# The general-path flag taken from all batches' scans, and two steps of the first batch moved off VectorE

**Profiler page.** How to read it: one execution, slowest core, us unless ns; L and a number is a source line. 1 busy time by engine, 2 the same in 40 slices (tenths; PEclk the granted TensorE clock), 3 DMA queues, 4 the chain that set the end, 5 groups by cost and what they waited for, 6 DMA issues and landing times.

```text
span 721.1 us, 13261 instructions
## 1 busy us (share of the span) xinstructions
PE 684.0 (95%) x5346; PEld 657.0 (91%) x5346; DVE 429.6 (60%) x700; ACT 298.2 (41%) x470; POOL 212.3 (29%) x267
## 2 busy tenths in 40 slices
PE   4787899989999999999999999998999999999998
PEld 3675889979999989999989999998999999999998
DVE  5986657784566765577753457555563464465324
ACT  5773374632465634454611314343432333333311
POOL 1028936531023550041000000064424442442320
PEclk9998899999999999999999999999999999999999
DMA  7798465653015553024036550231023004004001
GB/s 142 153 220 254 58 85 93 85 74 62 24 19 83 77 85 60 12 41 81 13 52 113 91 97 12 77 121 55 12 73 104 23 33 132 23 12 129 4 0 66
DMA packets 183614, 53.20 MB, mean 74 GB/s; under 512 B 168592, under 2 KB 180368, under 8 KB 183264
## 3 DMA queue, kind: packets, MB, share of 16 engines
q1 hardware_dynamic: 176864, 42.10, 29.4%
q0 software_dynamic: 5824, 9.05, 5.6%
q10 hardware_dynamic: 864, 1.18, 0.5%
HBM read 42.86 MB, written 9.44 MB: 73 GB/s over the span
## 4 chain that ended last, share of the span: by engine, by line
PE 75%; DVE 15%; ACT 6%; issue 3%; DMA 0%; DVEq 0%; ACTq 0%; SPq 0%
PE bank L1252 19%; PE bank L1254 19%; PE bank L1253 19%; PE ring_both L1296 2%; PE ring_both L1431 2%; PE bank L1326 2%; DVE hl L1072 2%; PE ring_both L1252 2%; PE ring_both L1254 2%; PE ring_both L1253 2%; DVE scores L1013 2%; PE bank L1320 1%; DVE qkd L992 1%; PE ring_both L1374 1%; DVE qkd L998 1%
## 5 line engine op out<-in xcount | busy, mean ns | idle before, releaser
L475 POOL DMA_DIRECT2D qk_blk<-in_k_dram x128 | 74.0, 587 | 104.0 <-DVE qkd L992 103.4
L1252 PE MATMUL bank<-uth,w1h 128*128 128x384 f32 x288 | 101.5, 353 | 1.9 <-DVE utl L1060 1.3
L729 POOL TENSOR_TENSOR zf<-xa,sincos 128x384 f32<-128x384 f32 x48 | 47.8, 1017 | 180.3 <-ACT sincos L844 180.3
L1252 PE MATMUL bank<-w2h,hh 128*128 128x384 f32 x288 | 99.8, 346 | 0.0
L1253 PE MATMUL bank<-utl,w1h 128*128 128x384 f32 x288 | 99.3, 345 | 0.0
L1254 PE MATMUL bank<-uth,w1l 128*128 128x384 f32 x288 | 99.1, 344 | 0.0
L1253 PE MATMUL bank<-w2l,hh 128*128 128x384 f32 x288 | 97.1, 337 | 0.0
L1254 PE MATMUL bank<-w2h,hl 128*128 128x384 f32 x288 | 97.1, 337 | 0.0
L1072 DVE SCALAR_TENSOR_TENSOR hl<-bank,hh 128x384 fp32r<-128x384 f32 x96 | 52.8, 551 | 64.7 <-ACT hh L809 63.9
L809 ACT ACTIVATE hh<-bank 128x384 fp32r<-128x384 f32 x96 | 45.8, 488 | 94.9 <-PE bank L1254 94.9
L1252 PEld LDWEIGHTS bank<-uth,w1h 128*128 128x128 f32 x288 | 55.4, 192 | 3.7 <-issue 1.9
(11 more groups left out here) (166 smaller groups left out, 1612.1 us busy)
## 6 DMA issues: line engine op xcount, KB each, us to landing
v_in<-in_v_dram SPq DMA_DIRECT2D x24, 192.0 KB, 3.5
xa<-x_spill SPq DMA_DIRECT2D x24, 192.0 KB, 3.6
xr<-x_spill SPq DMA_DIRECT2D x24, 192.0 KB, 3.5
out_dram<-out_t SPq DMA_DIRECT2D x24, 192.0 KB, 1.9
gate_raw<-in_f_logit_dram SPq DMA_DIRECT2D x3, 1152.0 KB, 8.9
x_spill<-u_tile POOLq DMA_DIRECT2D x18, 192.0 KB, 2.4
w_raw<-in_moe_w_ch_dram SPq DMA_DIRECT2D x3, 768.0 KB, 15.7
f_blk<-in_f_logit_dram SPq DMA_DIRECT2D x72, 32.0 KB, 2.5
```

What stands on the lines that cost most here:

```text
L475: queue.dma_start(dst[32 * i:32 * i + 32, p, 8 * half:8 * half + 8, 0:wide], rows.rearrange("(j r) d -> r j d", r=32)).then_inc(loaded[hal ...
L729: ins = pool.tensor_tensor(zf[:, k % 2, i, :], xa[:, k % C, :], sincos[k % 2][:, i, :], ALU.mult)
L1252: pe.matmul(out_ap, wh, xh, start=start, stop=False)
```

**Starting point.**

| what | value |
|---|---|
| time, median of 3 runs (lowest to highest) | 723.15 us (719.98 to 724.52) |
| the profiled execution, its time / its span | 722.86 us / 721.1 us |
| PE busy | 684.0 us (95%) |
| DVE busy | 429.6 us (60%) |
| ACT busy | 298.2 us (41%) |
| POOL busy | 212.3 us (29%) |
| chain that ended last, by engine | PE 75%, DVE 15%, ACT 6%, issue 3% |
| DMA | 53.20 MB, of it 3 loads of gates at 1152 KB |

**Computes.**

```python
f = 1.0 / (1.0 + np.exp(-f_logit))
for t in range(S):                                   # gated linear attention
    state = f[:, :, t, :, None] * state + np.einsum('bhd,bhe->bhde', k[:, :, t], v[:, :, t])
    y[:, :, t] = np.einsum('bhd,bhde->bhe', q[:, :, t], state)
x = y.transpose(0, 2, 1, 3).reshape(B, S, H * D)
u = x + ((x.transpose(0, 2, 1) @ U) @ V).transpose(0, 2, 1)   # rank-32 token mixing
x = u + np.maximum(u @ w_ch1, 0.0) @ w_ch2           # MLP, 384 -> 1536 -> 384
theta = x @ w_theta
u = x + w_tok_r @ (x * np.cos(theta)) + w_tok_i @ (x * np.sin(theta))
out = u + np.maximum(u @ w_ch, 0.0)
```

**Change tried.** The early load of the gates of batches 1 to 3, their exponentials and their sums are gone. Instead each chunk of every batch copies its scan ends (one small VectorE copy), and the flag is made from all 24 chunks after the last batch's attention. All engines read it and branch once, in front of the last MLP; the general path, if taken, now repeats the MLPs of batches 0 to 2 too. In the first batch ScalarE instead of VectorE adds 1 to the gates' exponentials, and GpSimd instead of VectorE makes the first product of the Newton step. The first MLP weights are loaded earlier, and GpSimd clears the pads after splitting them. TensorE's wait for a lead step no longer goes through GpSimd (`x_ready`), and the ring buffer that held the gates comes free with ScalarE's exponential.

```diff
 # SyncE: order of the first loads
             load_f(0)
-            for c in range(C - 1):
-                load_f(c + 1)
+            for c in range(C):
+                if c + 1 < C:
+                    load_f(c + 1)
                 load_qkv(c)
-            load_gate(1)
-            load_qkv(C - 1)
-            load_gate(2)
...
-            load_gate(3)
-            for n in range(3):
+                if c < 3:
+                    continue
+                n = c - 3
                 sp.dma_start(w1_raw[:, n, :], w_ch1[n * P:(n + 1) * P, :]).then_inc(s_w1[n], 16)
 # GpSimd
+            for c in range(C):
+                pool.wait_ge(act_p, c + 1)
+                if c >= 2:
+                    pool.wait_ge(pe_y, c - 1)
+                pool.tensor_tensor(kd(c), decay(c), keep(c), ALU.mult).then_inc(pool_x, 1)
+                pool.wait_ge(pool_x, c + 1)
...
-                pool.wait_ge(act_x, C * b + C)
-                pool.sem_inc(x_ready, 1)
 # ScalarE
                     act.activation(decay(c), pairs(ring_r[r_number(0, step) % 2]), ACT.Exp, scale=-1.0
                                    ).then_inc(act_e, 1)
+                    act.wait_ge(act_e, C * a + c + 1)
+                    act.activation(decay(c), decay(c), ACT.Identity, bias=cap[:, 0, P:P + 1]
+                                   ).then_inc(act_one, 1)
...
-            def gate_exp_of(a):
-                act.wait_ge(s_gate[a - 1], 16)
-                act.activation(gate_exp[a - 1][:, :], gate_raw[a - 1][:, :], ACT.Exp, scale=-1.0
-                               ).then_inc(act_gate, 1)
 # VectorE
                 elif kind == "G":
                     n = C * a + c
-                    if later(a):
-                        dve.wait_ge(act_one, C * (a - 1) + c + 1)
-                    else:
-                        dve.wait_ge(act_e, n + 1)
-                        dve.tensor_scalar(decay(c), decay(c), 1.0, None, ALU.add).then_inc(dve_r, 1)
-                        dve.wait_ge(dve_r, r_done(a, "f", c))
+                    dve.wait_ge(act_one, n + 1)
...
                 elif kind == "N":
                     n = C * a + c
-                    dve.wait_ge(act_p, n + 1)
+                    dve.wait_ge(dve_g, n + 1)
+                    dve.tensor_copy(ends[:, n, :], gains[:, 3 + c % 2, :, P - 1]).then_inc(dve_ends, 1)
...
                     if a == 0:
-                        dve.tensor_copy(ends[:, c, :], gains[:, 3 + c % 2, :, P - 1]).then_inc(dve_ends, 1)
-                    if n >= 2:
+                        dve.wait_ge(pool_x, c + 1)
+                    else:
+                        dve.wait_ge(act_p, n + 1)
                         dve.wait_ge(pe_y, n - 1)
-                    dve.tensor_tensor(kd(c), decay(c), keep(c), ALU.mult).then_inc(dve_x, 1)
-                    dve.wait_ge(dve_x, n + 1)
+                        dve.tensor_tensor(kd(c), decay(c), keep(c), ALU.mult).then_inc(dve_x, 1)
+                        dve.wait_ge(dve_x, n - C + 1)
                     dve.scalar_tensor_tensor(keep(c), kd(c), 2.0, keep(c),
                                              ALU.subtract, ALU.mult, reverse0=True).then_inc(dve_k, 1)
 # TensorE
                     at = r_number(a, (fill, c))
-                    if at >= 2:
-                        pe.wait_ge(dve_r, at - 1)
+                    gates = [n for n in range(C) if R_FIRST["f", n] == at - 2]
+                    if gates:
+                        pe.wait_ge(act_e, gates[0] + 1)
+                    elif at >= 2:
+                        pe.wait_ge(dve_r, taken(at - 2))
...
-            def gate_sums(a):
-                pe.wait_ge(act_gate, a)
-                for t in range(RT * D // DM):
-                    ins = pe.matmul(ring_m[a - 1][0:RC, 0:DM], in_chunk[:, :], gate_exp[a - 1][:, t * DM:(t + 1) * DM],
-                                    start=(t == 0), stop=(t == RT * D // DM - 1))
-                ins.then_inc(pe_sum, 1)
```

More of the change, by code:

```diff
@@ L87 @@
     UP0 += [("up", 0, _f)] + (TAIL_AT[_f] if _f < len(TAIL_AT) else [])
+UP0_ALONE = [("up", 0, _f) for _f in range(KF)]
 DN = [[("dn", _j, _i, _part) for _i in range(TI) for _part in range(3)] for _j in range(2)]
@@ L161 @@
                                      + LEAD + TAIL)}
+AGAIN = {}
+for _b in range(B):
+    for _s in LEAD + (TAIL if _b < B - 1 else []):
+        AGAIN[_b, _s] = len(AGAIN)
 LEAD_HI = {s: n for n, s in enumerate(s for s in LEAD + TAIL if s[0] == "t" or s == ("h", 1))}
@@ L179, in r_done, with taken, r_taken @@
     return r_number(a - (c < 0), (fill, c % C)) + 1
+def taken(n):
+    return n + 1 - sum(fill[0] == "f" and at <= n for fill, at in R_FIRST.items())
+def r_taken(a, fill, c=None):
+    return taken(r_done(a, fill, c) - 1)
 def pair(a, c):
@@ L432, in program @@
             "dve_decay", "dve_excess", "dve_keep", "dve_ring_r", "dve_grown", "dve_state", "dve_ring_m"))
-        x_ready = sem("x_ready")
         s_x2 = [sem(f"x2_stored{n}") for n in range(C)]
         s_x2_last = [sem(f"x2_last_stored{n}") for n in range(C)]
-        s_gate = [sem(f"gate_loaded{n}") for n in range(1, B)]
-        act_gate, pe_sum, dve_most, pe_most = (sem(n) for n in (
-            "act_gate_bf16", "pe_decay_sums", "dve_most", "pe_most_transposed"))
+        pool_x = sem("pool_excess")
+        pe_most, dve_most = sem("pe_most_transposed"), sem("dve_most")
         dve_ends, dve_flag = sem("dve_decay_ends"), sem("dve_general_flag")
-        dve_sums = sem("dve_gate_sums")
         g_loaded, g_pads, g_pe_t, g_act_t, g_dve_f = (sem(n) for n in (
@@ L447, in program @@
         g_lead_pe, g_lead_act, g_lead_dve = sem("g_lead_pe"), sem("g_lead_act_hi"), sem("g_lead_dve")
+        g_pe_m, g_act_hi, g_dve_m = sem("g_pe_ring_m"), sem("g_act_hi"), sem("g_dve_ring_m")
+        g_x2 = [sem(f"g_x2_stored{n}") for n in range(C)]
         g_stored, g_out_free, g_fixed = sem("g_stored"), sem("g_out_free"), sem("g_x_replaced")
@@ L535, in _ @@
             load_f(0)
-            for c in range(C - 1):
-                load_f(c + 1)
+            for c in range(C):
+                if c + 1 < C:
+                    load_f(c + 1)
                 load_qkv(c)
-            load_gate(1)
-            load_qkv(C - 1)
-            load_gate(2)
-            for n in range(3):
-                sp.dma_start(vw_raw[n * R:(n + 1) * R, :], V).then_inc(s_v3, 16)
-            sp.dma_start(uw[:, :, :], U.rearrange("(c p) r -> p c r", p=P)).then_inc(s_uw, 16)
-            load_gate(3)
-            for n in range(3):
+                if c < 3:
+                    continue
+                n = c - 3
                 sp.dma_start(w1_raw[:, n, :], w_ch1[n * P:(n + 1) * P, :]).then_inc(s_w1[n], 16)
+                if c == C - 2:
+                    for i in range(3):
+                        sp.dma_start(vw_raw[i * R:(i + 1) * R, :], V).then_inc(s_v3, 16)
+                    sp.dma_start(uw[:, :, :], U.rearrange("(c p) r -> p c r", p=P)).then_inc(s_uw, 16)
             load_f_pair(1, 0)
@@ L552, in _ @@
             load_v(1, 1)
+            for a, c in [(a, c) for a in range(1, B) for c in range(0, C, 2)][1:]:
+                load_f_pair(a, c)
+                load_v(a, c)
+                load_q_pair(a, c)
+                load_v(a, c + 1)
             sp.wait_ge(dve_flag, 1)
@@ L570, in _ @@
                     sp.sem_inc(g_out_free, 1)
[L571 to L575, removed]
+                for n in range(C):
+                    sp.wait_ge(g_x2[n], 16 * (B - 1))
             sp.wait_ge(pe_y, C * B)
@@ L649, in _ @@
                                base=0, pattern=[[1, P]], channel_multiplier=-1).then_inc(s_const, 1)
[L651 to L657, removed]
+            for sign, base, n in ((1, 0, 7), (-1, 63, 8)):
                 pool.wait_ge(s_const, n - 1)
@@ L661, in _ @@
                                    ).then_inc(s_const, 1)
[L664 to L669, removed]
+            for c in range(C):
[4 more added lines that the diff above has]
+                pool.wait_ge(pool_x, c + 1)
+            pool.wait_ge(s_v[(C - 1) % 3], 16 * (C // 3))
             for n in range(3):
@@ L676, in _ @@
                 pool.tensor_copy(w1h[:, n, :], w1_raw[:, n, :]).then_inc(pool_w1h, 1)
+            pool.wait_ge(pe_r, r_done(0, "k", C - 1))
+            pool.wait_ge(pool_w1h, 3)
+            for n, (blk, value) in enumerate(((f_blk, 60.0), (qk_blk, 0.0))):
+                for i in (1, 3):
+                    pool.memset(blk[32 * i:32 * i + 32, :, :, D - 32:32], value).then_inc(pool_pads, 1)
+                    pool.wait_ge(pool_pads, 2 * n + (i + 1) // 2)
             for n in range(3):
@@ L718, in _ @@
                             load_k_pair(b + 2, 2)
-                        first(b + 1)
+            pool.wait_ge(dve_flag, 1)
+            g_flag = pool.value_load(general[0:1, 0:1], min_val=0, max_val=1)
+            with pool.If(g_flag > 0):
+                pool.wait_ge(g_out_free, B * NP + 1)
+                for n in range(C):
```

(137 more changed lines are left out.)

168 lines of the change are left out of this document (71 added, 97 removed).

**Effect.** Change in run time: +0.41%.

| | kernel before | changed kernel |
|---|---|---|
| median of 20 runs (lowest to highest) | 720.44 us (718.91 to 724.52) | 723.51 us (720.88 to 727.44) |
| profiled execution, time / span | 722.86 / 721.1 us | 723.56 / 721.8 us |
| PE / DVE / ACT / POOL busy | 684.0 / 429.6 / 298.2 / 212.3 us | 678.2 / 426.2 / 294.3 / 220.2 us |
| chain: PE / DVE / ACT / issue | 75 / 15 / 6 / 3% | 71 / 16 / 8 / 4% |

The ratio to the kernel before is 1.0041, 95% interval 1.0027 to 1.0055: slower by about 3.1 us. Over all executions it is the other way round: the mean granted clock was 0.9874 in the 20 of the changed kernel and 0.9905 in 50 of the kernel before that ran beside the experiments.

A forecast was written before the change was run, and what follows sets the result against it. Gain only at the front, where engines hand chunks round up to about 52 us; TensorE is full from 125 us. -2.8 + 1.0 - 2.0 - 2.5 + 1.0 = -5.3 us, a little more from fewer loads: 717.0 us (711.0 to 722.0).

The forecast's parts named there:

- The flag's read and branch: In front of the last MLP, where TensorE is full: reading the flag and branching was counted as 1.0 us lost.
- Two steps leave VectorE: First batch's chunks: Newton product and +1 leave VectorE, product nearly hidden from second chunk; net 0.7 us each, 2.8 us gained.
- The first chunk: First batch's first chunk: nothing hides the slower steps on GpSimd and ScalarE there, so 1.0 us is lost.
- The gates' exponentials and sums: Before the last chunk's output: removing them, 2.66 and 1.32 us on the chain, much of it overlapped, gains 2.0 us.
- The way to the first MLP: Behind the last chunk's output: VectorE's reductions vanish and the 1.34 us weight splits get shorter; 2.5 us gained together.
- The strongest way to a slower time: GpSimd's product not hidden: six chunks pay 0.9 us plus 0.28 us, about 7 us, against 4.5 us removed; 726 us.
- little more: A small further gain, given no size, from 3.5 MB fewer loads, beyond the summed -5.3 us.

**Why the prediction was wrong.**

The prediction was 717.0 us (711.0 to 722.0); measured were 723.51 us, slower than before by 0.4% instead of faster. The main cause is the place of the flag's branch together with the code that it skips. The general path now repeats three MLPs, and TensorE and VectorE jump over that code at a place where TensorE has no slack, in front of the last MLP. TensorE's branch takes 3765 ns instead of 365 ns there, and the seam, from the last tile of one MLP to the first of the next, takes 29.39 us instead of 26.95 us. With the repeat left out on TensorE alone the branch took 365 ns again and the seam 27.88 us; left out on VectorE too, 26.93 us, and the kernel 720.75 us, not to be told from the 720.6 us of the kernel before (ratio 0.9990 to 1.0036).

**The flag's read and branch, put at 1.0 us: three times too small.** The forecast took this figure from no row, and did not ask how much code the branch skips. The read itself costs nothing visible: with it and without the long jumps the seam takes 26.93 us. What costs is the jump (2.44 us), and that the maximum over the scan ends stands on the way to the last chunk's scores. The last chunk takes 0.58 us longer there, and with the maximum moved behind the scores alone 0.51 us of that came back, though the one execution took 726.51 us at a granted clock of 0.981. Jump and last chunk together are 3.02 us. The trace of before could not have given the 3.8 us, since its jump was shorter and came while TensorE waited for VectorE anyway.

The Trainium skill (Runtime: NRT & Kernel Launch, section Instruction fetch mechanics) says that instructions are prefetched in sequence, and that a taken branch whose target is not among those that the engine holds stops it until a DMA has brought the target. The traces agree as far as they go: the same branch at the same place took 365 to 371 ns over the short path and 3391 to 3892 ns in the traces with the long one. That it is a DMA the engine waits for, no run here shows.

**Two steps leave VectorE, 0.7 us for each of four chunks, 2.8 us: right for three.** From masked scores to masked scores it is 6.72 us in the changed kernel against 7.48 us before, and GpSimd's product (1.27 us) was indeed hidden under the masking. Only from the first chunk to the second it is 7.07 us against 6.78 us, so about 2.0 us were gained. (The 0.35 us taken for VectorE's +1 was its stretch on the chain; the instruction takes 0.42 us.)

**The first chunk, 1.0 us lost: too small.** Its masked scores come at 19.17 us instead of 16.57 us, 2.6 us later. Nearly half of it is an accident of the edit: the new wait for the cleared pads makes the load of the exponential's table wait for TensorE's transposes too, and it starts at 5.32 us instead of 0.84 us. With that wait moved behind the exponential all chunks came 1.14 us earlier. The rest is mostly the slower steps themselves: ScalarE's +1 (0.72 us against VectorE's 0.43 us, on the way twice), and GpSimd's first product (1.72 us against 0.68 us) with the small copy of the scan ends beside it (1.17 us instead of 0.14 us).

**The gates' exponentials and sums, 2.0 us gained on the chain: this step failed.** The chain did list them, with 2.66 and 1.32 us, but the last chunk's outputs need its masked scores as well, and those were done at 55.28 us, 0.1 us before TensorE turned to the outputs; what was removed lay alongside. (This is read from the trace; no run put the exponentials and sums back alone.) Only VectorE's reductions in front of the masking (0.55 + 0.20 us) were in the way, and GpSimd's casts of the weights, which now come earlier, took that and more: they stretched VectorE's state multiply from 0.72 to 2.42 us. With the pads cleared first it took 0.72 us, and the masked scores came 1.49 us earlier.

The Trainium skill (SBUF — State Buffer, section Who interferes with whom) says that a VectorE instruction with two SBUF inputs contends with a GpSimd instruction that reads SBUF, but not with one that only writes it. The traces agree: VectorE's multiply of two SBUF tiles took 2.42 us beside GpSimd's casts, which read SBUF, and 0.72 us beside its memsets, which only write.

**The way to the first MLP, 2.5 us gained: not in this trace.** From the last masked scores to the first up-projection it is 15.51 us after and 15.17 us before. VectorE's shorter splits mostly became waits for TensorE and ScalarE, and in the changed kernel's execution TensorE fell to its half clock (1.2 of 2.4 GHz) for a part of that stretch: 0.72 granted in 54 to 60 us, against 1.00 before. In the run without the two long jumps, which has the same front and 1.00 granted there, it is 13.79 us, so some 1.4 us were to be had. (Over the whole stretch, 55 to 69 us, the grants were 0.66 in the changed kernel, 0.87 before and 0.81 in that run.)

**The strongest way to a slower time** that was named, GpSimd's product in the loop for 726 us, did not come; the slower time came through the branch, and no more than 1.0 us had been set aside for it.

**The start of the sum, and the loads.** The sum took off from 723.15 us, the median of three executions; over 20 the kernel before takes 720.44 us. From there the same terms end at 714.3 us, so the change itself was missed by 9.2 us, and the high start hid 2.7 us of that. The "little more" for 3.5 MB fewer loads has to be 0.85 us to reach 717.0 us; no run shows what those loads were worth.

**The granted clock: not in the forecast.** The 20 executions of the changed kernel had a mean granted clock of 0.9874, 50 of the kernel before 0.9905. Within one kernel 0.001 less went with some 0.45 us more, by a fit over 123 executions. By this estimate the changed kernel is 1.5 us slower than the kernel before at an equal clock, 1.5 us faster with the long jumps left out, and 3.7 us faster with everything mended. So by this count the two jumps come to some 3.0 us (2.44 us in the traces), the rest of the change gains a net 1.5 us, and about as much is lost again with the clock. Whether the change itself lowers the clock was not tested: the first batch's end stood partly at the half clock (0.50 to 0.68 granted in 56 to 60 us) in four of the seven traces with the changed front, and at full clock in the other three and in the one of before.

With the jumps, the table load, the order of GpSimd's work and the maximum all mended, the kernel took 717.55 us, 0.42% under the kernel before (ratio 0.9943 to 0.9972). So what is left of the change gains some 3 us, and in the changed kernel the two mishaps at the front (1.14 and 1.49 us) cancel much of it: with all mended the first up-projection starts 2.64 us earlier than in the changed kernel. How the front stands to before by itself can't be read closer than a microsecond from two traces: that of before lost 1.6 us in one chunk at 41 to 46 us (0.66 granted) and more at 78 to 86 us (0.57 granted), that of the changed kernel lost its part at 54 to 60 us.

**What to carry to other kernels.**

Code that never runs still costs where it is jumped over: put a rarely taken path's branch where the busy engine waits anyway, or keep the skipped code short on every engine whose next step is awaited, and look at the sequencer's own lines, for the gap is put down to some data wait. A step on the chain that ended last is worth only its lead over the second way into the same consumer; look up when the other input was ready before counting it. When work moves to GpSimd, list what VectorE does beside it with two SBUF operands, and when a wait is added to an activation, see whether a table load stands in front of it.

**What the runs showed that had not been expected.**

- With the long jump left out on TensorE alone, a branch of 72 ns on VectorE was followed by two microseconds in which it did not start work that was ready: the branch was over at 392.0 us and the input there at 393.06 us, the work began at 395.07 us. With VectorE's jump shortened too, it began at once. The cost of a jump need not stand in the branch's own duration.
- Where an activation got a second wait, one of the two went to the table load in front of it, which then ran 4.5 us later.
- A VectorE copy of 128x4 elements took 1.17 us beside GpSimd's product (13.76 us in the changed kernel), against 0.14 us. In all five chunks where the two overlapped, the copy ended within 0.04 us of the product (14.93 and 14.90 us in the first). That the product held it up was not tested.
- The half clock came in different stretches of the traces: before in 41 to 46 us (0.66 granted), where one chunk took 9.06 us instead of 7.49 us, and in 78 to 86 us (0.57); in the changed kernel in 54 to 60 us (0.72). Executions of one kernel spread over 6.6 us (720.88 to 727.44), twice the effect that was measured.
